# Block means of v from the windows already on chip, in place of a second load of v

## The edit

`v_tok` and its load go. TensorE multiplies each of the 12 windows of a pair with a constant, `own_mean`, that averages the window's own 64 rows into two of the 32 columns; the 12 products go to four column groups in turn, so that four partial results stand above each other in 128 rows (`sum_parts`). VectorE copies them, and one product with `merge` adds the four (`merge_parts`). The windows have three buffers and are loaded two pairs ahead. Sixteen weight chunks go beside the pairs, and expert 2's load waits only for the last values product. The second q load moves from ScalarE's queue to SyncE's, ScalarE zeroes the rows of the means once, and the setting of many semaphores to one moves from GpSimd to TensorE.

```diff
-BESIDE = (0, 1, 1, 1, 1, 1, 1, 1)
+BESIDE = (1, 2, 2, 2, 2, 2, 2, 3)
...
             load_k(0)
             load_k(1)
-            load_vtok(0)
             sp.wait_ge(pads_ready, 1)
             load_windows(0)
-            load_vtok(1)
+            load_q(1)
             load_k(2)
             load_q(2)
-            load_vtok(2)
+            load_windows(1)
...
                 if i > 0:
                     sp.wait_ge(xps_ready, GPP * i)
-                if i + 1 < PAIRS:
-                    load_windows(i + 1)
+                if i + 2 < PAIRS:
+                    load_windows(i + 2)
...
-            for n in range(sent, 2 * NCH):
-                load_chunk(n // NCH, n // NCH, n % NCH, 0, 2)
             sp.wait_ge(xps_ready, STEPS)
-            sp.wait_ge(tiles_ready, 1)
             for e in (2, 3, 4):
+                if e == 3:
+                    sp.wait_ge(tiles_ready, 1)
...
-            def sum_tokens(i):
-                dve.wait_ge(vtok_loaded[i % 3], 16 * (i // 3) + 16)
-                ge(dve, vs_ready, i - 1)
-                vt = vtok[i % 3]
-                v.tensor_tensor(vt[:, 0:4, :], vt[:, 0:4, :], vt[:, 4:8, :], ALU.add).then_inc(vred_step, 1)
-                dve.wait_ge(vred_step, 2 * i + 1)
-                v.tensor_tensor(vt[:, 0:2, :], vt[:, 0:2, :], vt[:, 2:4, :], ALU.add).then_inc(vred_step, 1)
-                dve.wait_ge(vred_step, 2 * i + 2)
-                v.tensor_tensor(vred[i % 2][:, :], vt[:, 0, :], vt[:, 1, :], ALU.add).then_inc(vred_ready, 1)
...
+            def copy_vpart(i, par):
+                dve.wait_ge(vpart_ready, i + 1)
+                v.tensor_copy(vpart[:, :], vpart_ps[par]).then_inc(vpart_copied, 1)
...
                 if gr == 0:
-                    pe.wait_ge(vwin_loaded[i % 2], 48 * (i // 2) + 48)
+                    pe.wait_ge(vwin_loaded[i % 3], 48 * (i // 3) + 48)
                     pe.wait_ge(vsum_placed, i + 1)
                 ge(pe, x_copied, s - 1)
                 if s % GPP == 0 and s // GPP + 1 < PAIRS:
-                    sum_values(s // GPP + 1, par)
+                    sum_parts(s // GPP + 1, par)
+                if s % GPP == 1 and s // GPP + 1 < PAIRS:
+                    ge(pe, vs_copied, s // GPP + 1)
+                    merge_parts(s // GPP + 1, par)
...
-            def sum_values(i, par):
-                pe.wait_ge(vred_ready, i + 1)
-                last = te.matmul(vs_ps[par], avg[:, :], vred[i % 2][:, :], start=True, stop=True)
-                last.then_inc(vs_ready, 1)
+            def sum_parts(i, par):
+                if i < 3:
+                    pe.wait_ge(sums_zeroed, i + 1)
+                pe.wait_ge(vwin_loaded[i % 3], 48 * (i // 3) + 48)
+                for n in range(TPP):
+                    g = n % CG
+                    last = te.matmul(vpart_ps[par][NSUM * g:NSUM * (g + 1), :], own_mean[:, n, :], vwin[i % 3][:, n, :],
+                                     start=(n < CG), stop=(n >= TPP - CG))
+                last.then_inc(vpart_ready, 1)
+            def merge_parts(i, par):
+                pe.wait_ge(vpart_copied, i + 1)
+                te.matmul(vs_ps[par], merge[:, :], vpart[:, :], start=True, stop=True).then_inc(vs_ready, 1)
```

More of the change, by code:

```diff
@@ L68 @@
 WARM = (3, 32)
-BESIDE = (0, 1, 1, 1, 1, 1, 1, 1)
+BESIDE = (1, 2, 2, 2, 2, 2, 2, 3)
 FLIGHT = 4
-VTOK = 8
 SPLIT = {2: 4, 3: 5, 4: NCH + 2, 5: 6, 6: 7, 7: NCH + 3, 8: NCH + 4, 9: NCH + 5, 10: NCH + 6, 11: NCH + 7}
@@ L124, in build @@
         qbd = [at(f"q_blockdiag{s}", p, [P, 2, S]) for s, p in enumerate((a, a + 6 * KB, b + 28 * KB))]
-        vwin = [at(f"v_window{s}", a + (12 + 6 * s) * KB, [P, TPP, 2 * D]) for s in range(2)]
+        vwin = [at(f"v_window{s}", a + p * KB, [P, TPP, 2 * D]) for s, p in enumerate((12, 18, 46))]
+        own_mean = at("own_mean", a + 52 * KB, [P, TPP, NSUM])
         kpad = [at(f"k_padded{s}", a + 24 * KB + 3328 * s, [P, S + QT]) for s in range(3)]
         keys = [at(f"keys{s}", a + 34 * KB + 6 * KB * s, [P, TPP, COLS]) for s in range(2)]
-        vtok = [at(f"v_tok{s}", p, [S // VTOK, VTOK, 2 * D])
-                for s, p in enumerate((a + 46 * KB, a + 50 * KB, 88 * KB))]
         nsc = [at(f"neg_scores{s}", a + (54 + 2 * s) * KB, [P, GT, COLS]) for s in range(2)]
@@ L136, in build @@
         vs = at("v_sum", r, [NSUM, 2 * D])
-        vred = [at(f"v_tok_sum{s}", r + 512 + 512 * s, [S // VTOK, 2 * D]) for s in range(2)]
-        avg = at("average", r + 1536, [S // VTOK, NSUM])
+        vpart = at("v_sum_parts", r + 512, [P, 2 * D])
+        block_mean = at("block_mean", r + 1024, [P, 2])
+        merge = at("merge", r + 1280, [P, NSUM])
         ksum = [at(f"k_summary{s}", r + 1664 + 96 * s, [P, NB]) for s in range(2)]
@@ L216, in build @@
         sc_ps, pt_ps, x_ps, xt_ps = bank[0:2], bank[2:4], bank[4:6], bank[6:8]
-        vs_ps = [x[0:NSUM, 2 * P:3 * P] for x in x_ps]
+        vpart_ps = [x[:, 2 * P:3 * P] for x in x_ps]
+        vs_ps = [x[0:NSUM, 3 * P:4 * P] for x in x_ps]
         rank_ps, idx_ps, gate_ps = bank[6], bank[4], bank[6]
@@ L222, in build @@
         k_loaded = [sem(f"k_loaded{s}") for s in range(3)]
-        vwin_loaded = [sem(f"vwin_loaded{s}") for s in range(2)]
+        vwin_loaded = [sem(f"vwin_loaded{s}") for s in range(3)]
         q_loaded = [sem(f"q_loaded{s}") for s in range(3)]
-        vtok_loaded = [sem(f"vtok_loaded{s}") for s in range(3)]
         q_zeroed, q2_zeroed, keys_made = sem("q_zeroed"), sem("q2_zeroed"), sem("keys_made")
@@ L233, in build @@
         const_step = sem("const_step")
-        ksum_ready, vred_step, vred_ready = sem("ksum_ready"), sem("vred_step"), sem("vred_ready")
+        ksum_ready, sums_zeroed, mean_ready, merge_ready = sem("ksum_ready"), sem("sums_zeroed"), sem("mean_ready"), sem("merge_ready")
+        vpart_ready, vpart_copied = sem("vpart_ready"), sem("vpart_copied")
         scores_ready, nmin_ready, exp_done = sem("scores_ready"), sem("nmin_ready"), sem("exp_done")
@@ L310, in load_q @@
                     sp.dma_start(qbd[i % 3][h, head, :], qT[i, h, :]).then_inc(q_loaded[i % 3], 16)
[L312 to L315, removed]
             def load_windows(i):
                 own = v2[i, :, :].rearrange("(t q) d -> q t d", q=QT)
-                par = i % 2
+                par = i % 3
                 sp.dma_start(vwin[par][NSUM + WINDOW:NSUM + WINDOW + QT, :, :], own).then_inc(vwin_loaded[par], 16)
@@ L331, in store_x, with load_chunk @@
                 sp.dma_start(xcols[:, t0:t1, P * c0:P * c1], x_tok[:, t0:t1, P * c0:P * c1]).then_inc(x_stored, 16)
-            def load_chunk(src, s, c, load=0, flight=FLIGHT):
-                if c >= flight:
-                    chunk_wait(sp, s, load, c - flight)
+            def load_chunk(src, s, c, load=0):
+                if c >= FLIGHT:
+                    chunk_wait(sp, s, load, c - FLIGHT)
                 sp.dma_start(wslot[s][:, c, :], weights[NCH * src + c, :, :]).then_inc(w_loaded[s][c % FLIGHT], 16)
@@ L359, in _ @@
                     load_k(i + 3)
-                    load_vtok(i + 3)
                 for n in range(sent, sent + BESIDE[i]):
@@ L411, in _ @@
             g = nc.gpsimd
-            for s in from_one:
-                pool.sem_inc(s, 1)
             def chain(ins):
@@ L422, in _ @@
             n = [0]
-            for s in range(2):
+            for s in range(3):
                 g.memset(vwin[s][:, 0, :], 0.0)
@@ L455, in _ @@
             make_keys(0)
[L458 to L462, removed]
+            chain(g.memset(block_mean[:, :], 1.0 / BLOCK))
+            chain(g.affine_select(out=block_mean[:, :], in_=block_mean[:, :], compare_op=ALU.is_ge, fill=0.0,
+                                  base=-(NSUM + WINDOW), pattern=[[-BLOCK, 2]], channel_multiplier=1))
+            chain(g.affine_select(out=block_mean[:, :], in_=block_mean[:, :], compare_op=ALU.is_ge, fill=0.0,
+                                  base=NSUM + WINDOW + BLOCK - 1, pattern=[[BLOCK, 2]], channel_multiplier=-1))
+            chain(g.memset(own_mean[:, :, :], 0.0))
+            flat = own_mean[:, :, :].rearrange("p n m -> p (n m)")
+            g.tensor_copy(bass.AP(flat.tensor, flat.offset, [flat.ap[0], [NSUM + 2, TPP], [1, 2]]),
+                          block_mean[:, :].rearrange("p (o b) -> p o b", o=1).broadcast_to([P, TPP, 2])).then_inc(mean_ready, 1)
             chain(g.memset(ident[:, :], 0.0))
@@ L534, in place_vsum @@
                 pool.wait_ge(vs_copied, i + 1)
-                ge(pool, xps_ready, GPP * (i - 1))
-                g.tensor_copy(vwin[i % 2][0:NSUM, :, :], vs[:, :].rearrange("p (o d) -> p o d", o=1)
+                ge(pool, xps_ready, GPP * (i - 2))
+                g.tensor_copy(vwin[i % 3][0:NSUM, :, :], vs[:, :].rearrange("p (o d) -> p o d", o=1)
                               .broadcast_to([NSUM, TPP, 2 * D])).then_inc(vsum_placed, 1)
@@ L652, in copy_xtok @@
                                   x_tok[:, t:t + 2, P * (PPB - 1):]).then_inc(x_stored, 16)
```

(34 more changed lines are left out.)

## The computation

```python
# block-sparse attention: 768 tokens, 2 x 8 heads of 64; block = 32, window = 16
k_sum = k.reshape(B, H, nb, block, D).max(axis=3)
v_sum = v.reshape(B, H, nb, block, D).mean(axis=3)          # 24 block means of v
scores_l = scale * q @ k.T, masked to |i - j| < window
scores_s = scale * q @ k_sum.T + log(block)
a = softmax(concat([scores_l, scores_s]))
x = a @ concat([v, v_sum])                                  # then (1536, 512)
# mixture of 8 experts, one expert per token, tokens with x @ w_skip <= 0 pass unchanged
y = gate * (relu(x @ w1[e]) @ w2[e]);  x = x + y
# dense layer
h = x @ w_in;  out = (h * cos(h)) @ w_out
```

## The kernel as it stood

| | us busy | share of the span |
|---|---|---|
| TensorE, matmuls | 451.0 | 89% |
| TensorE, weight loads | 373.6 | 74% |
| VectorE | 300.8 | 59% |
| ScalarE | 232.5 | 46% |
| GpSimd | 118.3 | 23% |

### Its profile

The page is one execution under the profiler, slowest core; times in us unless marked ns, Lnnn a source line. Parts: engine busy times, 40 slices in busy tenths (PEclk is TensorE's granted clock), DMA queues, the critical chain, the costliest instruction groups (busy, mean ns, idle before and its releaser), DMA issues.

```text
span 508.3 us, 13057 instructions
## 1 busy us (share of the span) xinstructions
PE 451.0 (89%) x5059; PEld 373.6 (74%) x5059; DVE 300.8 (59%) x789; ACT 232.5 (46%) x581; POOL 118.3 (23%) x178
## 2 busy tenths in 40 slices
PE   3588978737999996986899999999999999999996
PEld 3476766626788875875687888888888888888884
DVE  5886887265121110136798887677666767666664
ACT  2676776320333322245666654454444445445443
POOL 5867688215333441343000000000000000000000
PEclk9898999876999999999999999999999999999999
DMA  9999978097999999755000000040000002000002
GB/s 209 251 211 229 231 167 254 18 316 256 352 398 400 346 406 389 296 200 183 1 0 1 1 0 2 0 166 0 2 0 1 0 1 83 0 1 1 1 0 83
DMA packets 32795, 69.36 MB, mean 136 GB/s; under 512 B 4464, under 2 KB 14960, under 8 KB 32752
## 3 DMA queue, kind: packets, MB, share of 16 engines
q1 hardware_dynamic: 29856, 64.06, 40.4%
q0 software_dynamic: 1472, 3.02, 1.8%
q10 hardware_dynamic: 1424, 1.70, 1.1%
HBM read 60.84 MB, written 7.93 MB: 135 GB/s over the span
## 4 chain that ended last, share of the span: by engine, by line
PE 49%; DVE 3%; DMA 2%; ACT 1%; issue 1%; ACTq 0%; DVEq 0%; POOLq 0%
PE bank L1265 16%; PE bank L1267 16%; PE bank L1266 16%; DMA x_rows<-y_out,rows_to_store 1%; PE bank L1380 1%; DVE reduced L1107 1%; DVE reduced L1110 1%; DMA x_tile<-x_rows 1%; ACT h_copy L757 1%; DVE x2T L1091 0%; DVE reduced L1113 0%; ACT turns L754 0%; DVE gT_lo L1122 0%; DVE wout_lo L1077 0%; ACT turns L761 0%
## 5 line engine op out<-in xcount | busy, mean ns | idle before, releaser
L1265 PE MATMUL bank<-wout_hi,gT_hi 128*128 128x512 f32 x192 | 75.2, 391 | 3.4 <-DVE gT_lo L1122 2.9
L1265 PE MATMUL bank<-x2T,win_hi 128*128 128x512 f32 x192 | 75.6, 394 | 1.6 <-DVE x2T L1091 1.6
L1267 PE MATMUL bank<-x2T,win_lo 128*128 128x512 f32 x192 | 74.8, 390 | 0.0
L1266 PE MATMUL bank<-x2T,win_hi 128*128 128x512 f32 x192 | 74.8, 389 | 0.0
L1267 PE MATMUL bank<-wout_hi,gT_lo 128*128 128x512 f32 x192 | 74.8, 389 | 0.0
L1266 PE MATMUL bank<-wout_lo,gT_hi 128*128 128x512 f32 x192 | 74.7, 389 | 0.0
L761 ACT ACTIVATE turns<-reduced,half_pi 128x512 f32<-128x512 f32 x48 | 34.7, 724 | 72.1 <-DVE reduced L1113 72.1
L754 ACT ACTIVATE turns<-bank,quarter 128x512 f32<-128x512 f32 x48 | 33.1, 689 | 61.8 <-PE bank L1267 61.8
L1103 DVE TENSOR_SCALAR turns<-turns 128x512 f32<-128x512 f32 x48 | 20.5, 427 | 55.9 <-ACT turns L754 55.9
L1316 PE MATMUL bank<-w_slot,xT_tile 128*32 128x128 f32 x1152 | 45.7, 286 | 3.8 <-issue 3.2
L1335 PE MATMUL bank<-w_slot,hidden_T 128*32 128x128 f32 x1152 | 42.8, 275 | 5.1 <-issue 4.2
(11 more groups left out here) (178 smaller groups left out, 779.1 us busy)
## 6 DMA issues: line engine op xcount, KB each, us to landing
w_slot<-weights SPq DMA_DIRECT2D x80, 512.0 KB, 6.4
k_padded<-k_T SPq DMA_DIRECT2D x8, 384.0 KB, 9.6
v_tok<-v_pairs SPq DMA_DIRECT2D x8, 384.0 KB, 10.3
v_window<-v_pairs SPq DMA_DIRECT2D x8, 384.0 KB, 7.5
out<-out_stage SPq DMA_DIRECT2D x12, 256.0 KB, 2.1
x_tile<-x_rows SPq DMA_DIRECT2D x10, 256.0 KB, 4.5
q_blockdiag<-q_T SPq DMA_DIRECT2D x12, 192.0 KB, 9.9
x_rows<-x_tok SPq DMA_DIRECT2D x1, 1536.0 KB, 9.0
```

The lines of the kernel that those rows point to most:

```text
L1265: te.matmul(out_ap, a[0], b[0], start=start, stop=False)
L1266: te.matmul(out_ap, a[0], b[1], start=False, stop=False)
L1267: return te.matmul(out_ap, a[1], b[0], start=False, stop=stop)
```

## Forecast, written ahead of the run

The prediction took TensorE to set the attention's pace. It summed +2 us over seven pairs, -2 us at the start and about -1 us for the clock to -1 us: 510 us, range 505 to 515.

## Measured

New time over old: 0.9918, so faster.

The changed kernel took 508.31 us (median of 20 runs, 503.31 to 512.73), the kernel before 512.33 us (median of 20, 506.71 to 515.91). The ratio is 0.9918, with a 95% interval of 0.9891 to 0.9946: 4.2 us faster. Ratios leave disturbed runs out, so they can differ a little from the quotient of two medians.

The account below looks back on a forecast made before the run.

Parts of the forecast that it names:

- within 1%: Whole kernel: the predicted case of a time within 1% of the kernel before, chance 0.58.
- early weights: Weight loads: freeing the DMA engines after the attention was given nothing, as no expert boundary in the trace waits for weights.
- two wrong terms: Attention, per pair of heads: 24 passes of new matmuls at +1.45 us, and TensorE idling less at -1.1 us.
- The chain: Opening of a pair: TensorE waits for GpSimd's copy, that for the normalisation, which waited 1.14 us for VectorE's additions.
- The wait: Opening of a pair: TensorE's idle time falls from 1.47 to about 0.4 us as the normalisation moves up about 1.1.
- The cost of the new products: Attention, per pair: twelve products in 24 passes take 1.45 us, and the merging product about 0.35 us.
- the attention's steady part: Attention's pairs of heads: -1.1 - 0.38 + 1.45 + 0.35 = +0.3 us per pair, seven times, +2 us.
- the old product: Opening of a pair: TensorE's old sum of block means goes, 0.38 us less per pair.
- The start: Start of the kernel: two token sums leave VectorE while TensorE waits, 3.58 us of it at 23.29; 2 us taken back.
- The clock: TensorE: idling less, it should lose its clock less often; about 1 us taken back.
- the way to the other side: Attention: windows and two weight chunks per pair keep DMA behind TensorE; 1 us per pair would make 519 us.

## Review

### Why the prediction was right, and where its terms were off

The prediction was 510 us, 1 us under the time before, most likely within 1%; the kernel measured 508.31 against 512.33 us, 0.8% faster. The main cause is the one that it named first: VectorE no longer adds v tokens between two steps of the attention. With the new means kept and three idle additions of the old shapes put back on VectorE for each pair of heads, the ratio to the kernel before went from 0.9868 to 1.0027, a loss of some 8.1 us, with loads and products unchanged. Against the whole change, which has the early weights too (0.9915, on the same chip), the loss was 5.7 us. That the total came so near is in part luck, since two wrong terms of the sum pull against each other.

**The chain was read rightly.** The prediction said that TensorE waits at the opening of each pair of heads for GpSimd's copy of the block means, which waits for the normalisation, which waits for VectorE. In the kernel before, after the change, and with the additions put back, TensorE went on 0.21 to 0.22 us after that copy had ended. The wait was to fall from 1.47 to about 0.4 us and fell to 0.60; with the additions put back it was 1.13. In the kernel before, with nothing but two of the three additions left out, it fell from 1.47 to 0.59 us as well, and a pair took 9.65 us in place of 10.6. The normalisation moved up by 0.88 us and not by 1.1, because VectorE now waits for TensorE's scores in its place.

**The cost of the new products was mis-sized, and with it the sign of the attention's steady part.** The prediction took the 24 passes at 1.45 us, from a row in which 32 passes of the shape took 1.93 us. That row lay in a stretch with a granted clock of 0.50; in the kernel after, at full clock, the same 32 took 1.08 us, and the 24 passes took 0.86 us. The Trainium skill, "TensorE: Matmul & The Clock Gate", Part 1: The HAM clock gate, has the clock at one of two levels, 1.2 or 2.4 GHz; the granted clocks of 0.50 and 1.00 beside the two durations agree with it. The same part of the Trainium skill says that the starts of small matmuls lie never closer than about 25 ns; here (0.86 - 0.27) / 23, with 0.27 us for the last pass, gives 26 ns, just above it. But at half clock the same 24 passes took 1.51 us, (1.51 - 0.42) / 23 or 47 ns apart, so the distance goes with the clock, and that this limit sets it isn't shown. With the measured sizes a pair is -0.87 for the wait, -0.38 for the old product, +0.86 and about +0.33 for the new ones, -0.06 us in all, where the prediction had +0.3. Three pairs that can be compared in the traces went from 10.52, 10.61 and 10.71 us to 10.46, 10.47 and 10.59. Over seven pairs the terms give -0.4 us in place of +2: the products were too dear by 4.3 us and the wait's gain too large by 1.6. The 2.6 us between them are most of the 3 us by which the kernel beat the forecast.

**The start was given 2 us, for a wait that hardly changed.** The prediction pointed to a wait of 3.58 us at 23.29; after the change it is still 3.46 us, at 20.60. What went is a wait of 1.99 us for the first token sum, at 14.59. The first step after the start-up came at 24.11 us before and at 22.95 and 22.60 us in two traces after, 1.2 to 1.5 us sooner. In the kernel before with five late loads of v left out, whose start is nearly the same program, that step came at 25.16 us, so one trace fixes the size no better than to about 1 us.

**The clock was put at 1 us, and by estimate that is about right.** The mean granted clock over all runs on one chip was 0.9617 before and 0.9668 after. At 2 x (1 - clock) of the span this is 39 and 34 us at half clock; 5 us less of it, in which a TensorE always busy would lose half, is worth at most some 2.5 us. A straight line through clock and time of the 23 runs before gives 2.3 us less for every 0.01 more, so 1.2 us. That TensorE keeps its clock more often because it idles less is argued and wasn't tried by itself. With -0.4 for the pairs and -1.2 to -1.5 for the start this adds up to about -3 us; the rest of the 4.2 us, whose interval reaches from 2.8 to 5.6, isn't located.

**Early weights were given nothing; alone they cost.** Put into the kernel before without the rest, they made it slower, ratio 1.0066 (1.0019 to 1.0113). In that trace the windows of v landed last at two openings of a pair, where TensorE waited 1.79 and 2.80 us, some 0.3 and 1.3 us longer than for GpSimd's copy alone. This is the way to the other side that the prediction had priced at 519 us. In the changed kernel it doesn't happen: without the second copy of v, and with windows loaded two pairs ahead, no opening waits for a window. The new means without the early weights measured 0.9868 (0.9821 to 0.9915), the whole change 0.9915 (0.9882 to 0.9948), each beside the same kernel before. So the early weights may cost some 2.4 us in it too, but the intervals overlap, and the two were measured on different chips. In the traces the difference lies in the last steps of the attention, at half clock in both traces of the changed kernel and at full clock in the one trace of the new means alone. Early loads aren't needed to bring that about: those steps also ran at half clock, in whole or in part, in the kernel before and in the new means with VectorE's additions put back, neither of which has them. Whether they make it more frequent is left open.

**The missing traffic gained no time by itself.** With five of the eight loads of the second copy left out, k landed after 5.0 us in place of 10.7 and a pair still took 10.61 us. Its use may be to make room for the windows; windows two pairs ahead beside the second copy weren't tried.

### What to carry to other kernels

Before a duration is taken from a row, look at the granted clock of its stretch: a row taken at half clock priced the new products at 1.45 us where they took 0.86, and here that turned a small gain into a small loss. An engine at 60% busy can still set the pace if a long operation of its stands between a result and the one who waits for it; putting idle work of the old size back in the same place shows this in one run, and leaves the data as they are. Work left out of a kernel that routes by data changes the routing, so then only the stages before it can be compared.

### What was not expected of the hardware

The trace's brackets named ScalarE, or nothing, for a wait that ended 0.21 to 0.22 us after GpSimd's copy, before the change, after it, and with the additions put back. And from the last scores product to the first product of routing the same instructions took 17.0 us (86.60 to 103.60) at full clock and 21.0 us (86.48 to 107.44) at half clock, and 19.3 us (88.76 to 108.02) in the kernel before, which fell to half clock on the way: 4 us, as much as the whole change, hang on the level at which TensorE runs the last steps of the attention.
